# Down projection of the first MLP in 384-column groups with two alternating PSUM banks

## The edit

`down` works on three tiles (384 columns) at a time, four groups instead of six, and goes through the four output blocks of 128 one after the other, each over all of w_out's rows, into two PSUM banks by turns: 384 matmuls of 384 columns instead of 576 of 256. ScalarE empties each block by a copy of its own, four in a group, set in its order between the scalings of the next three tiles; the third block has to wait until the first is emptied. `up` runs four tiles ahead of the transposes instead of two, with four buffers for the scaled tiles (`solu`), and VectorE's and ScalarE's orders change with it. The larger buffers lie where two quarters of w1 were, so those are loaded later. `project` follows `hidden` by four blocks. The diff, with the renumbering of the helpers by one tile index left out in part:

```diff
@@ -55,8 +55,13 @@
     PR = 6
 
     GT = 256
+
+    WIDE = 3
+    WT = WIDE * P
     TOK = B * S
     GROUPS = TOK // GT
+    BTILES = TOK // P
+    WIDES = TOK // WT
     KD = DM // P
     K1 = F1 // P
...
@@ -67,7 +72,7 @@
     CPER = CT // GT
     CTILES = CT // P
     BLOCKS = CGROUPS * K2
-    LAG_D = 3
+    LAG_D = 4
     GRING = 4
     QUARTERS = 4
...
@@ -174,11 +179,13 @@
                                   for n, name in enumerate(("dist", "keep", "fill")))
         g_key_i = at("g_key_i", XH + 12 * S, [P, S], i32)
 
-        lnh = at("lnh", WK, [P, K1, GT], f32r)
-        lnl = at("lnl", WK + 8192, [P, K1, GT], f32r)
-
-        eb = at("eb", M2 + 24576, [P, 2, F1])
-        solu = at("solu", M2 + 57344, [P, 2, F1])
+        lnh = at("lnh", WK, [P, K1, WT], f32r)
+
+        lnl = at("lnl", M2 + 16384, [P, K1, WT], f32r)
+        eb = [at("eb0", M2 + 28672, [P, F1]), at("eb1", WK + 12288, [P, F1])]
+        solu_at = at("solu", M2 + 49152, [P, 4, F1])
+
+        solu = [solu_at[:, (n + 2) % 4, :] for n in range(4)]
 
         gh, gl = ([at(f"g{part}{n}", WK + off + 2048 * k, [P, CT], f32r)
                    for n, off in enumerate((20480, 24576, 0, 4096))] for k, part in enumerate("hl"))
...
@@ -312,15 +319,16 @@
                              w1[:, QF * n:QF * (n + 1)].rearrange("(k p) n -> p k n", p=P)).then_inc(w1_in[n], 16)
 
             sp.wait_ge(x_ready, STEPS)
-            for n in range(QUARTERS - 1):
+            for n in range(QUARTERS // 2):
                 load_w1(n)
 
-            sp.wait_ge(h_done, 2 * GROUPS)
+            sp.wait_ge(h_done, BTILES)
             for n in range(PARTS):
                 load_weights(w2_raw, w2, w2_in, n)
 
-            sp.wait_ge(tr_done, 4 * GROUPS)
-            load_w1(QUARTERS - 1)
+            sp.wait_ge(tr_done, 2 * BTILES)
+            for n in range(QUARTERS // 2, QUARTERS):
+                load_w1(n)
             for g in range(CGROUPS):
                 for t in range(CTILES):
                     sp.wait_ge(ostg_ready, CTILES * g + t + 1)
...
@@ -426,37 +434,44 @@
 
                     pool.wait_ge(x_ready, STEPS // B)
                     split_x(0, X_AT[m])
-            for m in range(2):
-                split_x(1, m)
+            for g in range(1, GROUPS // B):
+                for m in range(2):
+                    split_x(g, m)
             for n in range(K1):
                 split_out(n)
-            for g in range(GROUPS // B - 1, GROUPS):
-                if g == GROUPS // B:
-                    pool.wait_ge(x_ready, STEPS)
-                if g >= 2:
-                    for m in range(2):
-                        split_x(g, m)
-            for n in range(QUARTERS - 1):
-                split_w1(n)
-            for g in range(GROUPS - 1):
-                pool.wait_ge(x2_evac, 2 * (g + 1))
+            pool.wait_ge(x_ready, STEPS)
+            for g in range(GROUPS // B, GROUPS):
                 for m in range(2):
                     split_x(g, m)
+            for n in range(QUARTERS // 2):
+                split_w1(n)
+
+            def split_x2(g):
+
+                pool.wait_ge(x2_evac, KD * -(-GT * (g + 1) // WT))
+                for m in range(2):
+                    split_x(g, m)
+
+
+            EARLY = GT * GROUPS - WT
+            for g in range(EARLY // GT):
+                split_x2(g)
 
             for f in range(K1):
                 if f < K1 - 1:
                     pool.wait_ge(wo_free, f + 1)
                 else:
-                    pool.wait_ge(x2_done, 2 * GROUPS)
+                    pool.wait_ge(x2_done, KD * WIDES)
                 split_w2(f)
-            pool.wait_ge(x2_evac, 2 * GROUPS)
-            for m in range(2):
-                split_x(GROUPS - 1, m)
-            pool.wait_ge(x2_done, 2 * GROUPS)
+                if f == 3:
+                    pool.wait_ge(x2_done, KD * WIDES)
+                    split_w1(2)
             for f in range(K1, K2):
                 split_w2(f)
                 if f == K1 + 1:
-                    split_w1(QUARTERS - 1)
+                    split_w1(3)
+            for g in range(EARLY // GT, GROUPS):
+                split_x2(g)
 
         @block.tensor
         def _(pe):
...
+            def ln_transposes(n):
+                pe.wait_ge(ln_ready, n + 1)
                 for c in range(2):
-                    wait(pe, lnl_ready, 2 * (2 * g + t) + c - 1)
-                    for n in range(4):
-                        last = nc.tensor.transpose(trps[c][:, P * n:P * (n + 1)],
-                                                   solu[:, t, P * (4 * c + n):P * (4 * c + n + 1)], ident[:, :])
+                    wait(pe, lnl_ready, 2 * n + c - 1)
+                    for i in range(4):
+                        last = nc.tensor.transpose(trps[c][:, P * i:P * (i + 1)],
+                                                   solu[n % 4][:, P * (4 * c + i):P * (4 * c + i + 1)], ident[:, :])
                     last.then_inc(tr_done, 1)
 
             def down(g):
-                pe.wait_ge(lnl_ready, 4 * g + 4)
-
-                for n in range(2):
+
+                for m in range(KD):
+                    wait(pe, x2_evac, KD * g + m - 1)
                     for kk in range(K1):
-                        if g == 0 and n == 0:
+                        if m == 0 and kk % 4 == 0:
+
+                            pe.wait_ge(lnl_ready, 2 * WIDE * (g + 1) - 1 + kk // 4)
+                        if m == 0 and g == 0:
                             pe.wait_ge(wo_ready, kk + 1)
-                        for m in (n, n + 2):
-                            if n == 0 and kk == 0:
-                                wait(pe, x2_evac, 2 * g + m // 2 - 1)
-                            for w, y in ((woh, lnh), (woh, lnl), (wol, lnh)):
-                                last = nc.tensor.matmul(x2ps[m // 2][:, GT * n:GT * (n + 1)],
-                                                        w[:, kk, P * m:P * (m + 1)], y[:, kk, :],
-                                                        start=(kk == 0 and w is woh and y is lnh),
-                                                        stop=(kk == K1 - 1 and w is wol))
-                            if n and kk == K1 - 1:
-                                last.then_inc(x2_done, 1)
-                        if n and g == GROUPS - 1 and kk < K1 - 1:
+                        for w, y in ((woh, lnh), (woh, lnl), (wol, lnh)):
+                            last = nc.tensor.matmul(x2ps[m % 2][:, 0:WT], w[:, kk, P * m:P * (m + 1)], y[:, kk, :],
+                                                    start=(kk == 0 and w is woh and y is lnh),
+                                                    stop=(kk == K1 - 1 and w is wol))
+                        if m == KD - 1 and g == WIDES - 1 and kk < K1 - 1:
                             last.then_inc(wo_free, 1)
+                    last.then_inc(x2_done, 1)
 
             pe.wait_ge(ident_ready, 1)
             def keep_busy(n):
...
@@ -617,34 +631,38 @@
 
                     pe.wait_ge(max_done, 4 * m)
                     pe.wait_ge(wi_ready, 2 * KD)
-                    up(0, 0, parts=range(0, 2))
+                    up(0, parts=range(0, 2))
                 if m == STEPS - 1:
-                    up(0, 0, parts=range(2, 4))
+                    up(0, parts=range(2, 4))
             values(STEPS - 4)
             transposes(STEPS - 2)
             pe.wait_ge(max_done, 4 * STEPS)
-            up(0, 1, parts=range(0, 2))
+            up(1, parts=range(0, 2))
             values(STEPS - 3)
             transposes(STEPS - 1)
-            up(0, 1, parts=range(2, 4))
+            up(1, parts=range(2, 4))
             values(STEPS - 2)
             values(STEPS - 1)
 
+            up(2)
 
             pe.wait_ge(p0_evac, STEPS)
             pe.wait_ge(p1_evac, STEPS)
-            ln_transposes(0, 0)
-            up(1, 0)
-            up(1, 1, parts=range(0, 2))
-            ln_transposes(0, 1)
-            up(1, 1, parts=range(2, 4))
+            ln_transposes(0)
+            up(3)
+            ln_transposes(1)
+            up(4)
+            up(5)
+            ln_transposes(2)
+            up(6)
             pe.wait_ge(x_ready, STEPS)
             down(0)
-            for g in range(1, GROUPS - 1):
-                for t in range(2):
-                    ln_transposes(g, t)
-                    up(g + 1, t)
-                down(g)
+            for n in range(WIDE, BTILES - WIDE):
+                ln_transposes(n)
+                if n + 4 < BTILES:
+                    up(n + 4)
+                if n % WIDE == WIDE - 1 and n // WIDE < WIDES - 2:
+                    down(n // WIDE)
 
             def hidden(n):
 
...
@@ -685,15 +702,18 @@
                 if f < K2 - 1:
                     last.then_inc(d_done, 1)
 
-            ln_transposes(GROUPS - 1, 0)
-
-            pe.wait_ge(solu_done, 2 * GROUPS - 1)
+
+            pe.wait_ge(solu_done, BTILES - 1)
             hidden(0)
-            ln_transposes(GROUPS - 1, 1)
```

(220 more changed lines are left out.)

## The computation

```python
def _moe_ref(x, w_in, w_out, g_ln):              # x 1536 x 512, w_in 512 x 1024
    h = x @ w_in
    h_max = np.max(h, axis=-1, keepdims=True)
    e = np.exp(h - h_max)
    sm = e / (np.sum(e, axis=-1, keepdims=True) + 1e-09)
    solu = h * sm
    mu = np.mean(solu, axis=-1, keepdims=True)
    var = np.mean((solu - mu) ** 2, axis=-1, keepdims=True)
    ln = (solu - mu) / np.sqrt(var + 1e-06) * g_ln
    return (ln @ w_out).astype(np.float32)       # w_out 1024 x 512

def _moe2_ref(x, w_in, w_out, alpha):            # w_in 512 x 2048, w_out 2048 x 512
    h = x @ w_in
    g = np.maximum(h, 0.0) + alpha * np.minimum(h, 0.0)
    return (g @ w_out).astype(np.float32)
```

## The kernel as it stood

| | |
|---|---|
| median of 3 runs | 493.81 us (493.4 to 493.84) |
| the profiled execution | 493.41 us, its span 491.6 us |
| TensorE busy | 483.9 us (98% of the span), 3320 matmuls |
| VectorE, ScalarE, GpSimd busy | 259.6, 142.8, 181.8 us |
| granted TensorE clock | 1.0 of full speed over the span |
| share of the chain that ended last: `hidden`, `project` | 26%, 27% |
| share of the chain: `up`, `down` | 12%, 12% |

### Its profile

How to read it: one execution, slowest core, us unless ns; L and a number is a source line. 1 busy time by engine, 2 the same in 40 slices (tenths; PEclk the granted TensorE clock), 3 DMA queues, 4 the chain that set the end, 5 groups by cost and what they waited for, 6 DMA issues and landing times.

```text
span 491.6 us, 8561 instructions
## 1 busy us (share of the span) xinstructions
PE 483.9 (98%) x3320; PEld 412.7 (84%) x3320; DVE 259.6 (53%) x690; ACT 142.8 (29%) x363; POOL 181.8 (37%) x256
## 2 busy tenths in 40 slices
PE   8999999999999999999999999999999999999997
PEld 7778877889999999989888888888888888888885
DVE  7989976676757575761543443344334333433340
ACT  4878873424323232331111111121111112111112
POOL 4689996999991303034999100000000000000000
PEclk9999999999999999999999999999999999999999
DMA  6887651330000000461000000020000002000002
GB/s 193 258 226 223 174 186 45 141 117 2 1 0 1 1 1 1 147 227 55 0 1 0 2 0 0 1 85 1 0 1 0 0 2 86 1 0 2 0 0 87
DMA packets 17212, 27.92 MB, mean 57 GB/s; under 512 B 1489, under 2 KB 8209, under 8 KB 17169
## 3 DMA queue, kind: packets, MB, share of 16 engines
q1 hardware_dynamic: 16352, 26.95, 17.2%
q10 hardware_dynamic: 816, 0.39, 0.3%
HBM read 24.20 MB, written 3.15 MB: 56 GB/s over the span
## 4 chain that ended last, share of the span: by engine, by line
PE 85%; DVE 5%; POOL 5%; ACT 3%; issue 2%; DVEq 0%; ACTq 0%; POOLq 0%
PE bank L680 27%; PE bank L662 26%; PE bank L560 12%; PE bank L587 12%; POOL pr L414 3%; PE bank L519 2%; ACT pr L709 2%; PE bank L502 2%; PE bank L572 2%; PE bank L485 1%; PE bank L600 1%; POOL wil L375 1%; DVE sb L1005 1%; DVE den L1013 1%; DVE stats L1073 1%
## 5 line engine op out<-in xcount | busy, mean ns | idle before, releaser
L1153 DVE TENSOR_SCALAR gw<-bank,acol 128x512 f32<-128x512 f32 x48 | 36.0, 750 | 158.5 <-PE bank L662 158.5
L861 ACT ACTIVATE gh<-gw 128x512 fp32r<-128x512 f32 x48 | 30.4, 633 | 216.3 <-DVE gw L1155 216.3
L662 PE MATMUL bank<-xh,w1h 128*128 128x512 f32 x192 | 74.9, 390 | 0.0
L662 PE MATMUL bank<-xh,w1l 128*128 128x512 f32 x192 | 74.7, 389 | 0.0
L662 PE MATMUL bank<-xl,w1h 128*128 128x512 f32 x192 | 74.7, 389 | 0.0
L680 PE MATMUL bank<-w2h,gh 128*128 128x512 f32 x192 | 74.7, 389 | 0.0
L680 PE MATMUL bank<-w2l,gh 128*128 128x512 f32 x192 | 74.7, 389 | 0.0
L680 PE MATMUL bank<-w2h,gl 128*128 128x512 f32 x192 | 74.7, 389 | 0.0
L587 PE MATMUL bank<-lnh,woh 128*128 128x256 f32 x192 | 54.4, 283 | 0.2 <-issue 0.2
L587 PE MATMUL bank<-lnh,wol 128*128 128x256 f32 x192 | 54.3, 283 | 0.0
L587 PE MATMUL bank<-lnl,woh 128*128 128x256 f32 x192 | 54.3, 283 | 0.0
(11 more groups left out here) (99 smaller groups left out, 816.3 us busy)
## 6 DMA issues: line engine op xcount, KB each, us to landing
w_raw<-in_moe_w_in SPq DMA_DIRECT2D x4, 1024.0 KB, 7.6
w_raw<-in_moe_w_out SPq DMA_DIRECT2D x4, 1024.0 KB, 9.5
vw<-in_v SPq DMA_DIRECT2D x8, 384.0 KB
out<-ostg SPq DMA_DIRECT2D x12, 256.0 KB, 2.1
qT<-in_q SPq DMA_DIRECT2D x7, 384.0 KB, 4.1
kT<-in_k SPq DMA_DIRECT2D x7, 384.0 KB, 5.0
wi_raw<-in_moe_w_in SPq DMA_DIRECT2D x4, 512.0 KB, 4.5
wo_raw<-in_moe_w_out SPq DMA_DIRECT2D x4, 512.0 KB, 4.6
```

Of the source, the lines that this page charges most:

```text
L662: last = nc.tensor.matmul(gps[n % 4], w[:, q, kk, P * c:P * (c + 1)], x, start=(kk == 0 and w is w1h and x is hi), stop=(kk == KD - 1 and ...
L861: nc.scalar.activation(gh[n % GRING][:, :], gw[:, n % 2, :], ACT.Copy).then_inc(gh_ready, 1)
L1153: nc.vector.tensor_scalar(dst, src, 0.0, acol[:, f:f + 1], ALU.min, ALU.mult).then_inc(gneg_done, 1)
```

## On the chip

The kernel now needs 0.64% less time.

| | before | after |
|---|---|---|
| median | 493.83 us (493.4 to 493.88, 6 runs) | 490.61 us (490.59 to 490.64, 6 runs) |
| span of a profiled execution | 491.6 us | 488.8 us |
| matmuls | 3320 | 3128 |
| TensorE busy, granted clock | 483.9 us, 1.0 | 480.9 us, 1.0 |

After takes 0.9936 of the time of before (95% interval 0.9924 to 0.9948), 3.22 us less. The prediction was 491.8 us, 2.0 us less.

The account below looks back on a forecast made before the run. TensorE was taken to bound the kernel in the first MLP, at full clock. Gains of 3.1 us less 1.4 us back gave a net 1.7 to 2.2 us, so 491.8 us, between 490.6 and 493.6 us.

Parts of the forecast that it names:

- what the first down of before had lost: First MLP: the first down took 11.75 instead of 11.51 us; this loss of 0.24 us should go.
- The saving by fewer matmuls: First MLP's downs: six of 96 matmuls take 69.1 us, four of 96 take 66.7 us, 2.4 us less.
- whatever its width: TensorE's matmuls: the line through 256 and 512 columns gives each a fixed 0.0123 us, independent of its columns.
- The wait at the tail: Last transposes of the first MLP: their 0.46 us wait for VectorE's low part should go.
- What was to come back: First MLP: new waits in the first two groups and around the start-up give 1.4 us back.
- waiting for the first bank to be emptied: First two groups' downs: bank emptied after 8.5 us, third block wants it at 8.3; 0.3 us lost in each.
- the seventh up: Before the first down: it waits for tile 4's product, behind tile 2's normalisation; about 0.8 us lost.
- The risk of a long wait: Evacuations and start-up order stall TensorE 1 us per group: 4 us back against 3.1, 494.8 us; slower had chance 0.08.

## Afterwards

### Why the prediction was right in direction and too small in size

The main cause: the kernel is bound by TensorE in the first MLP, and the downs (its second product, by w_out) now stream the same columns in 384 matmuls instead of 576. A float32r matmul with its own load of 128 x 128 weights steps by 0.120 us at 256 columns, 0.1735 at 384 and 0.2267 at 512: its columns at 2.4 GHz (0.1067, 0.160, 0.2133 us) and about 0.0133 us more each time. The traces have 69.30 us of downs before and 66.77 us after, 2.53 us less, of the measured 3.22 us. Of these, 2.42 us are the fewer matmuls (the fixed time taken as 0.0133 us gives 192 x 0.0133 = 2.55 us, an estimate), 0.24 us is what the first down of before had lost, and 0.13 us went into short waits in the new downs. Two runs bear out that the count itself costs time: with each 384-column matmul made as two of 192, and the order of the new kernel kept, it took 509.57 us, and with each 512-column matmul of the second MLP's first product made as two of 256 it took 498.55 us. The second cause is a wait at the end of the first MLP that the new order removes, 0.76 us.

- **The saving by fewer matmuls.** The prediction laid a line through 256 and 512 columns and read 2.4 us from it. That held: 2.42 us, and the 0.24 us that the first down had lost, counted beside it, came back too. The claim beside it, that the fixed cost is the same "whatever its width", is wrong: with each of down's matmuls made as three of 128 columns the step was 0.1115 us, and as two of 192 columns 0.1116 us, where the line says 0.067 and 0.093. Those kernels took 552.0 and 509.6 us. The line was used between two measured widths, so the error did no harm to the forecast; used for narrower matmuls it would have missed by 51 and 14 us.
- **The wait at the tail.** The last tile's transposes waited for VectorE, and the prediction took the 0.46 us that the record names as idle. The time that went was 0.76 us: with the first blocks of the second MLP each moved one place forward around these transposes, and nothing else changed in the kernel before, it went from 493.88 to 493.12 us. The term was 0.3 us too small. Matmuls overlap, so the record counts idle time only from the end of the last one (216.87 us), 0.18 us after the next could have started, and the transposes behind the wait took 0.13 us longer than others.
- **What was to come back (the term that was furthest off).** 1.4 us were forecast: 0.3 us in each of two downs, waiting for the first bank to be emptied, and 0.8 us in the seventh up (the first product of the seventh tile), waiting for the fifth tile's product on VectorE. Measured: downs of 16.73 and 16.71 us against 16.66 undisturbed, and an up of 5.72 us against 5.48, about 0.4 us together. Both waits stand where they were put. In the downs the path through VectorE and ScalarE was made too long by adding full lengths, where one instruction starts about 0.1 us before its forerunner's record ends: the sum was 8.5 us, the trace has 8.2, and the limit was 8.33, so an error of 0.3 us decided between waiting and not. The 0.8 us were put down without a sum, so which part of them was too large can't be said; the product ended at 116.58 us and the up began at 116.73.
- **The risk of a long wait** (slower, 494.8 us) was real: the first bank was empty only 0.1 us before it was wanted. With ScalarE's scaling of the second tile set ahead of its first two copies, TensorE waited 15.9 us in three downs, its clock was at half for a while behind each wait, and the kernel took 512.25 us. Where the copies stand in ScalarE's order is what lets the wide downs pay.
- **In sum**: gains of 3.1 us were forecast (2.4, 0.24 and 0.46) and 3.4 found (2.42, 0.24 and 0.76); losses of 1.4 us were forecast and 0.4 found. That makes 3.0 of the measured 3.22 us. The other 0.2 are small differences at the start of the MLP, such as a gap of 0.15 us ahead of the first down that is gone. The prediction's own sum is 3.1 - 1.4 = 1.7 us; its forecast of 2.0 us stood above that and was still short by 1.2 us, most of it the 1.0 us of waits that did not come.
- **The range** reached from 490.6 to 493.6 us, and the median of 490.61 us lies 0.01 us inside it, with two of six runs below. The direction was reasoned; that the time fell inside the range was luck.

The Trainium skill, page "TensorE: Matmul & The Clock Gate", section "Back-to-back issue gap", gives N / 2.4 + 2.5 ns for an isolated warm matmul of N columns, and for streams with weight loads 81 ns at 128 and 131 ns at 512 columns. Neither is what these float32r streams show: 111.5 ns at 128, and N / 2.4 + 13.3 ns from 256 to 512; by its 2.5 ns the downs would have saved 0.5 us (an estimate), and the measurement decides. The same page, section "LDWEIGHTS (loading the stationary operand)", gives P / 1.2 ns for loading P columns of weights, 107 ns for 128; the floor of 111.5 ns here is close to it. It is probably the weight load that holds narrow matmuls: matmuls of 128 columns in the attention part, whose weights are 64 columns wide, step by 59 ns (32 in 1.90 us). But they differ in more than the weight load, and no run changed it alone, so this stays argued.

### What to carry to other kernels

Where TensorE sets the time, count matmuls as well as columns: here each one cost 13 ns beside its columns from 256 columns up, and with 128 columns of weights at least 111 ns in all, so narrowing to 192 or 128 columns cost far more (19 and 61 us) than widening won. Read the step from the chain (time over count) at the widths that the kernel already has, interpolate between them, and measure before going outside them. When a wait hangs on a few tenths of a microsecond, use start-to-start times from the timeline and not sums of lengths, and check what the engine that empties the banks does first.

### What the runs showed of the hardware that was not expected

- A float32r matmul with its own load of 128 x 128 weights steps by 0.1115 us at 128 and 0.1116 us at 192 columns, then by 0.120, 0.1735 and 0.2267 us at 256, 384 and 512. A matmul of 128 columns with weights of 116 x 64 in the attention part steps by 0.059 us (32 in 1.90 us).
- Halving the matmuls of the second MLP's first product to 256 columns made the product behind it slower as well, whose matmuls stayed at 512: 2.75 us for 12 instead of 2.72.
- At half clock the extra 13 ns are gone: 384 columns step by 0.32 us, which is 384 at 1.2 GHz.
- In a wait of 6.8 us (130.8 to 137.6 us) TensorE's granted clock fell while the engine stood still: it was 1.00 until 135 us and 0.50 from 136 us. The matmuls stepped by 0.17 us again 5 us after the wait's end. Behind a wait of 2.2 us the matmuls first stepped at full speed (0.17 us) and fell to 0.32 us only 1 us after they had resumed, for 3 us. Three waits of 15.9 us together cost 22.2 us.
